# The first head's bits written straight into the score operands, the second head's bits right behind

**Profiler page.** One profiled execution on the slowest core, in us unless ns is written; L12 is line 12 of the kernel. 1 busy time (PEld: TensorE's weight loads), 2 busy tenths in 40 slices (PEclk: granted clock), 3 DMA queues, 4 the chain that ended last, 5 costly groups with the idle time before them and its releaser, 6 DMA issues.

```text
span 779.2 us, 11744 instructions
## 1 busy us (share of the span) xinstructions
PE 756.5 (97%) x3712; PEld 637.0 (82%) x3712; DVE 436.3 (56%) x757; ACT 355.2 (46%) x701; POOL 321.9 (41%) x267
## 2 busy tenths in 40 slices
PE   4999999999999999999999999999999999999998
PEld 2788888888888888888888888888888888888886
DVE  1999999999997565335343577763222321222213
ACT  2889889889886333334233333342212222121212
POOL 4789889889899996000000165660000000000000
PEclk8999999999999999999999999999999999999999
DMA  5533523523222333000000032220000100010001
GB/s 195 178 111 107 163 76 107 163 76 107 82 81 68 127 131 109 0 1 1 0 1 1 0 109 89 100 82 1 0 1 1 54 0 0 0 54 1 1 0 55
DMA packets 17871, 47.35 MB, mean 61 GB/s; under 512 B 2289, under 2 KB 4465, under 8 KB 17841
## 3 DMA queue, kind: packets, MB, share of 16 engines
q1 hardware_dynamic: 17840, 46.94, 18.6%
HBM read 38.87 MB, written 3.15 MB: 54 GB/s over the span
## 4 chain that ended last, share of the span: by engine, by line
PE 73%; DVE 9%; issue 5%; POOL 5%; ACT 4%; DMA 2%; SPq 1%; DVEq 0%; POOLq 0%; ACTq 0%
PE ps L575 28%; PE ps L498 28%; PE ps L475 5%; DVE g_raw L815 5%; PE ps L489 5%; PE ps L461 2%; PE ps L464 2%; PE ps L432 2%; POOL probs L355 2%; DVE g_mid L812 1%; POOL k_b L340 1%; ACT g_mid L697 1%; ACT g_hi L703 1%; ACT probs L621 1%; DMA k_raw<-kk 1%
## 5 line engine op out<-in xcount | busy, mean ns | idle before, releaser
L498 PE MATMUL ps<-x_hi,w 128*128 128x512 f32 (+1 forms) x768 | 252.1, 390 | 0.0
L823 DVE TENSOR_TENSOR g_lo<-g_raw,g_hi 128x512 fp32r<-128x512 f32 x96 | 70.2, 731 | 244.6 <-ACT g_hi L703 244.6
L703 ACT ACTIVATE g_hi<-g_raw 128x512 fp32r<-128x512 f32 x96 | 60.7, 632 | 289.8 <-PE ps L575 228.0
L498 PEld LDWEIGHTS ps<-x_hi,w 128*128 128x128 f32 x768 | 144.1, 188 | 29.6
L498 PE MATMUL ps<-x_lo,w 128*128 128x512 f32 (+1 forms) x384 | 149.4, 389 | 0.0
L575 PE MATMUL ps<-g_hi,w 128*128 128x512 f32 x384 | 125.9, 389 | 0.3 <-DVE g_lo L823 0.3
L575 PE MATMUL ps<-w,g_hi 128*128 128x512 f32 x384 | 118.3, 389 | 0.0
L312 POOL TENSOR_SCALAR w<-stage 128x1024 fp32r<-128x1024 f32 x32 | 38.2, 1194 | 166.9 <-PE ps L575 165.7
L753 DVE TENSOR_TENSOR p_lo<-ps,p_hi 128x384 fp32r<-128x384 f32 x192 | 97.9, 551 | 9.6 <-ACT p_hi L631 7.8
L355 POOL TENSOR_SCALAR probs<-probs,row_inv 128x768 f32<-128x768 f32 x96 | 86.9, 909 | 23.4 <-DVE row_inv L747 23.4
L631 ACT ACTIVATE p_hi<-ps 128x384 fp32r<-128x384 f32 x192 | 84.7, 489 | 24.5 <-PE ps L475 22.5
(11 more groups left out here) (48 smaller groups left out, 902.8 us busy)
## 6 DMA issues: line engine op xcount, KB each, us to landing
stage<-weights SPq DMA_DIRECT2D x32, 512.0 KB, 3.3
qk_raw<-qk SPq DMA_DIRECT2D x16, 384.0 KB, 3.5
q_raw<-qq SPq DMA_DIRECT2D x16, 384.0 KB, 3.1
k_raw<-kk SPq DMA_DIRECT2D x16, 384.0 KB, 3.8
q_a<-q_b SPq DMA_DIRECT2D x16, 192.0 KB
v_raw<-v SPq DMA_DIRECT2D x16, 192.0 KB, 2.4
out<-stage SPq DMA_DIRECT2D x12, 256.0 KB, 2.1
q_b<-bits SPq DMA_DIRECT2D x16, 54.0 KB
```

Source lines behind the costliest of these rows:

```text
L498: last = nc.tensor.matmul(ps[:, f % H_BANKS, :], w[:, f, wp, k * P:(k + 1) * P], xs[:, k, bass.ds(t * TOK, TOK)], start=(k == 0 and wp == ...
L703: nc.scalar.activation(g_hi[:, slot, :], g_raw[:, slot, :], ACT.Copy).then_inc(g_hi_ready, 1)
L823: nc.vector.tensor_tensor(g_lo[:, slot, :], g_raw[:, slot, :], g_hi[:, slot, :].bitcast(F32), ALU.subtract).then_inc(g_split, 1)
```

**Starting point.**

| what | value |
|---|---|
| device time, median of 3 runs | 781.04 us (781.0 to 781.43) |
| the profiled execution's own time | 781.19 us |
| its span in the trace | 779.2 us |
| TensorE (PE) matmul busy | 756.5 us, 97% |
| VectorE (DVE) busy | 436.3 us, 56% |
| ScalarE (ACT) busy | 355.2 us, 46% |
| GpSimd (POOL) busy | 321.9 us, 41% |
| mean granted TensorE clock | 0.996 |

**Task.**

```python
# q, k, v: (2, 8, 768, 64); proj: (64, 6)
q_bits = (np.einsum('bhsd,dk->bhsk', q, proj) > 0)
k_bits = (np.einsum('bhsd,dk->bhsk', k, proj) > 0)
mask = bucket(q_bits)[..., :, None] == bucket(k_bits)[..., None, :]
scores = np.where(mask, q @ k.T / 8, -1e9)
x = softmax(scores) @ v                         # as (1536, 512)
h = x @ w_in;   g = where(h >= 1, h, where(h <= -1, 0, (h + 1)**2 / 4));  x = g @ w_out
h = x @ w_in2;  g = h - tanh(h);                                          return g @ w_out2
```

**Change tried.** For the first head of the first pair the bit products of q and k are made alone, in banks 4 and 5 and with their 18 rows each at rows 0 and 32; VectorE thresholds them straight into `q_b` and `k_b`. ScalarE writes the high part of q into `q_a` and again its first 64 rows into `q_b`, VectorE subtracts the lower 64 rows of `q_a` in place, and GpSimd makes k's low part. The second head's bit products go to banks 6 and 7 at once behind the first's; its bits are still copied by DMA, its high q is made in `q_a` and copied to `q_b`, and GpSimd makes its low parts ahead of its loop. The input of the first bit product is loaded from ScalarE's queue, and the loads are put in another order. The first pair is taken out of SyncE's loop.

```diff
--- before.py
+++ after.py
@@ -41,7 +41,9 @@
 MROWS = 3 * NBITS
 HROWS = 2 * MROWS
 BROWS = D + MROWS
-MCOLS = 4 * HROWS + 2
+KCOL = 32
+FIRST = 4 * HROWS + 2
+MCOLS = FIRST + KCOL + MROWS + 2
 LINE = 128
 
 KC = DM // P
@@ -102,7 +104,9 @@
         ident = sb("ident", [P, P])
         mask_s = sb("mask_s", [P, 2 * LINE])
         proj_s = mask_s[:, 0:4 * HROWS].rearrange("p (s r) -> p s r", s=2)
-        row_const = mask_s[:, 4 * HROWS:MCOLS]
+        row_const = mask_s[:, 4 * HROWS:FIRST]
+        first_proj = mask_s[:, FIRST:FIRST + KCOL + MROWS]
+        k_const = mask_s[:, FIRST + KCOL + MROWS:MCOLS]
 
 
         with ExitStack() as att:
@@ -158,7 +162,13 @@
         q_scaled = sem("q_scaled")
         q_hi_ready = sem("q_hi_ready")
         k_hi_ready = sem("k_hi_ready")
+        first_qk_loaded = sem("first_qk_loaded")
+        first_bits = sem("first_bits")
+        first_q_hi = sem("first_q_hi")
         first_k_split = sem("first_k_split")
+        second_q_hi = sem("second_q_hi")
+        second_q_low = sem("second_q_low")
+        first_rows = sem("first_rows")
         qk_split = sem("qk_split")
         v_hi = sem("v_hi")
         v_split = sem("v_split")
@@ -245,26 +255,31 @@
                                  bits[row:row + MROWS, :].bitcast(F32)).then_inc(rows_copied[s], 16)
 
             sp.dma_start(mask_s[:, 0:MCOLS], mask_consts[:, :]).then_inc(const_loaded, 16)
-            load_pair(0)
             load_qk(0, 0)
+            sp.dma_start(qk_raw[:, 1, :], qk[1, :, :]).then_inc(pair_loaded, 16)
             load_qk(1, 1)
-            sp.wait_ge(qk_split, 1)
-            copy_q_hi(0)
-            sp.wait_ge(bits_ready, 2)
-            copy_bits(0)
             load_v(0, 0)
             load_v(1, 1)
+            sp.wait_ge(qk_split, 1)
+            sp.wait_ge(first_k_split, 1)
+            sp.wait_ge(first_q_hi, 1)
+            load_qk(2, 0)
             sp.wait_ge(bits_product, 2)
             load_pair(1)
-            sp.wait_ge(first_k_split, 1)
-            load_qk(2, 0)
 
             def pair(p):
                 last = isinstance(p, int) and p == PAIRS - 1
                 before = isinstance(p, int) and p == PAIRS - 2
-                sp.wait_ge(qk_split, 2 * p + 2)
-                copy_q_hi(1)
-                copy_bits(1)
+                if isinstance(p, int) and p == 0:
+                    sp.wait_ge(bits_ready, 2)
+                    copy_bits(1)
+                    sp.wait_ge(second_q_hi, 1)
+                    sp.dma_start(q_b[0:D, 1, :].bitcast(F32), q_a[0:D, 1, :].bitcast(F32)).then_inc(rows_copied[1], 16)
+                    sp.wait_ge(qk_split, 2)
+                else:
+                    sp.wait_ge(qk_split, 2 * p + 2)
+                    copy_q_hi(1)
+                    copy_bits(1)
                 if last:
                     return
                 load_qk(2 * p + 3, 1)
@@ -282,7 +297,8 @@
                 sp.wait_ge(v_split, 2 * p + 2)
                 load_v(2 * p + 3, 1)
 
-            with sp.Fori(0, PAIRS - 2) as p:
+            pair(0)
+            with sp.Fori(1, PAIRS - 2) as p:
                 pair(p)
             pair(PAIRS - 2)
             pair(PAIRS - 1)
@@ -370,16 +386,21 @@
                 pool.tensor_tensor(w[:, slot, 1, :], stage[:, i, :], w[:, slot, 0, :].bitcast(F32),
                                    ALU.subtract).then_inc(w_ready, 1)
 
+            def low_k(s):
+
+                return pool.tensor_tensor(k_b[0:D, s, :], k_raw[0:D, s, :], k_a[0:D, s, :].bitcast(F32), ALU.subtract)
+
             def pair(p, drain=False):
                 last = isinstance(p, int) and p == PAIRS - 1
+                first = isinstance(p, int) and p == 0
                 for n in range(PT_TILES):
                     old = trailing(p, n, SCALE_LAG)
                     if old and not (drain and n >= SCALE_LAG):
                         normalise(*old)
                     if not drain:
-                        if n == 0:
+                        if n == 0 and not first:
                             split_q(p, 1, PT_TILES * p)
-                        if n == 1:
+                        if n == 1 and not first:
                             split_k(p, 1)
                         if n == 3:
                             split_v(p, 0)
@@ -402,9 +423,21 @@
 
 
             scale_q(0, 0)
-            pool.wait_ge(q_hi_ready, 1)
-            low_q(0).then_inc(qk_split, 1)
+            pool.wait_ge(k_hi_ready, 1)
+            low_k(0).then_inc(first_k_split, 1)
+            pool.wait_ge(first_k_split, 1)
             scale_q(0, 1)
+            pool.wait_ge(q_scaled, 2)
+            pool_round(q_a[:, 1, :], q_raw[:, 1, :]).then_inc(second_q_hi, 1)
+            pool.wait_ge(second_q_hi, 1)
+            pool.tensor_tensor(q_a[D:P, 1, :], q_raw[D:P, 1, :], q_a[D:P, 1, :].bitcast(F32), ALU.subtract)\
+                .then_inc(second_q_low, 1)
+            pool.wait_ge(qk_split, 1)
+            pool.sem_inc(q_hi_ready, 1)
+            pool.wait_ge(second_q_low, 1)
+            pool.wait_ge(k_hi_ready, 2)
+            low_k(1).then_inc(qk_split, 1)
+            pool.wait_ge(qk_split, 2)
             pair(0)
             with pool.Fori(1, PAIRS - 1) as p:
                 pair(p)
@@ -427,11 +460,23 @@
         def _(pe):
             def bit_products(p, c):
 
-                pe.wait_ge(pair_loaded, 32 * (p + 1))
+                pe.wait_ge(pair_loaded, 32 * p + 16)
                 for s in range(2):
                     last = nc.tensor.matmul(score_bank(BITS_TURN[c])[0:2 * HROWS, 0, :], proj_s[:, s, :],
                                             qk_raw[:, s, c * HALF:(c + 1) * HALF], start=(s == 0), stop=(s == 1))
                 last.then_inc(bits_product, 1)
+
+            def first_products(c):
+
+                pe.wait_ge(first_qk_loaded, 16)
+                nc.tensor.matmul(ps[0:KCOL + MROWS, PT0 + c, 0:HALF], first_proj, qk_raw[:, 0, c * HALF:(c + 1) * HALF],
+                                 start=True, stop=True).then_inc(first_bits, 1)
+
+            def second_products(c):
+
+                pe.wait_ge(pair_loaded, 16)
+                nc.tensor.matmul(ps[0:2 * HROWS, PV0 + c, 0:HALF], proj_s[:, 1, :], qk_raw[:, 1, c * HALF:(c + 1) * HALF],
+                                 start=True, stop=True).then_inc(bits_product, 1)
 
             def bank_free(p, turn):
 
@@ -454,7 +499,10 @@
                     pe.wait_ge(qk_split, 2 * p + s + 1)
                     if isinstance(p, int) and p == 0 and s == 0:
                         pe.wait_ge(first_k_split, 1)
-                    pe.wait_ge(rows_copied[s], 48 * (p + 1))
+                        pe.wait_ge(first_q_hi, 1)
+                        pe.wait_ge(first_rows, 4)
+                    else:
+                        pe.wait_ge(rows_copied[s], 48 * (p + s))
                 bank_free(p, turn)
                 q = slice(i * P, (i + 1) * P)
                 for c in range(2):
@@ -532,8 +580,10 @@
                             bit_products(p + 1, c)
 
             pe.wait_ge(const_loaded, 16)
-            bit_products(0, 0)
-            bit_products(0, 1)
+            first_products(0)
+            first_products(1)
+            second_products(0)
+            second_products(1)
             pe.wait_ge(ident_ready, 1)
             pair(0)
             with pe.Fori(1, PAIRS - 1) as p:
@@ -675,9 +725,11 @@
                             round_k(p + 1, 0, PT_TILES * p + QT)
                         exponent(p, n)
 
+            act.dma_start(qk_raw[:, 0, :], qk[0, :, :]).then_inc(first_qk_loaded, 16)
             round_k(0, 0, 0)
             act.wait_ge(q_scaled, 1)
-            nc.scalar.activation(q_b[:, 0, :], q_raw[:, 0, :], ACT.Copy).then_inc(q_hi_ready, 1)
+            nc.scalar.activation(q_a[:, 0, :], q_raw[:, 0, :], ACT.Copy).then_inc(q_hi_ready, 1)
+            nc.scalar.activation(q_b[0:D, 0, :], q_raw[0:D, 0, :], ACT.Copy).then_inc(first_q_hi, 1)
             pair(0)
             with act.Fori(1, PAIRS - 1) as p:
                 pair(p)
@@ -728,6 +780,21 @@
                 wait_from(dve, rows_copied[1], 48 * p)
                 nr = 2 * HROWS
                 nc.vector.tensor_scalar(bits[:, c * HALF:(c + 1) * HALF], score_bank(BITS_TURN[c])[0:nr, 0, :],
+                                        row_const[0:nr, 0:1], row_const[0:nr, 1:2], ALU.is_gt, ALU.mult)\
+                    .then_inc(bits_ready, 1)
+
+            def first_threshold(dst, row, consts, c):
+
+                dve.wait_ge(first_bits, c + 1)
+                nc.vector.tensor_scalar(dst[D:D + MROWS, 0, c * HALF:(c + 1) * HALF],
+                                        ps[row:row + MROWS, PT0 + c, 0:HALF], consts[row:row + MROWS, 0:1],
+                                        consts[row:row + MROWS, 1:2], ALU.is_gt, ALU.mult).then_inc(first_rows, 1)
+
+            def second_threshold(c):
+
+                dve.wait_ge(bits_product, c + 1)
+                nr = 2 * HROWS
```

(20 more changed lines are left out.)

**Outcome.** New time over old: 0.9923, so faster.

The changed kernel takes 775.01 us (median of 4 runs, 774.46 to 776.09) beside 781.02 us for the kernel before: ratio 0.9923, 95% interval 0.9911 to 0.9935, so 6.0 us less. The profiled execution took 774.66 us, its span is 772.9 us instead of 779.2.

What follows compares the result with a forecast made beforehand. TensorE was taken as the later limit, so an earlier first score moves everything behind it: 5.2 us from the start plus about 0.5 from the clock, sum 5.7, giving 775.4 us, 8 times in 10 between 773.6 and 777.8.

Steps and rivals of the forecast that it cites:

- The start of the scores: First pair's first score: predicted to start near 11.0 us instead of 16.2, 5.2 us less.
- VectorE's four thresholds and its subtraction: Ahead of the first score: thresholds of 0.68 us each end about 9.6 if the first product starts at 5.5, subtraction at 11.0.
- The second head's products in the pause: Ahead of the first score: TensorE does the second head's two products, 2.7 us of the 5.36, from about 8 to 11.
- The clock: First scores, before at granted clock 0.50: without TensorE's pause, about 0.5 us more if the clock rises with the work's start.
- The way to a slower end: Second head's row copies queue behind four 384 KB loads, GpSimd's chain delays the first normalisation: over 7 us lost, 783 us.
- The fear that the input on ScalarE's queue would wait for its table load: At the kernel's start: the milder slowing case, the bit input comes behind ScalarE's table load, costing 1 us.

**Why the prediction was right, and where the numbers under it were not.**

The main cause of the measured outcome: the first score waits no more for three DMA copies and for a first head whose inputs came behind other loads. It starts at 10.5 us instead of 16.2, and since TensorE is busy 105.05 of 108.00 us in the attention's later stretch, with the change and without, the head start lasts to the end. The kernel takes 775.01 us instead of 781.02 (ratio 0.9923, 0.9911 to 0.9935); the forecast was 775.4.

- **The start of the scores.** Forecast 11.0 us, 5.2 us earlier; measured 10.47, 5.8 us earlier. That VectorE's four thresholds and its subtraction set the start was right: the chain of waits is VectorE's alone from 6.5 to 12.5 us. They ended earlier than forecast for two reasons. The first bit product started at 4.92 us instead of the assumed 5.5, so the thresholds were done at 9.3 instead of 9.6. And the subtraction took 1.02 us instead of the 1.34 of a row of the kernel before. That row was no price of a subtraction: it began while GpSimd was still subtracting and waited for it, as the new one did for 0.2 us, and each ended 0.8 us behind GpSimd's. The first head's q and k were there at 6.8 us (7.1 was the estimate), but they were not what the start waited for.
- **Each part was needed.** With only the bits copied by DMA again the kernel took 778.46 us (first score at 12.7 us), with only the high part of q copied 778.19 us (12.1), with only the old order of the loads 777.87 us (12.3). Each alone takes back 1.5 to 3.3 us, depending on the part and on which of the changed kernel's two medians (6.0 and 4.8 us less than the kernel before beside it) it is measured by.
- **The second head's products in the pause.** The prediction placed them there, but gave that place no price. With them behind the first score tile the kernel took 779.01 us, though its first score was as early: TensorE paused 2.8 us ahead of it and then ran at the lower pace, and the products took 2.76 us in front of the second tile, where the later pairs' take 1.45.
- **The clock.** The forecast was that without a pause ahead of the scores the clock rises with the work's start, worth 0.5 us. From the first score to the first transposes it took 6.85 us instead of 7.98, about 1.1 us less, and the granted clock from 16.2 to 21.0 us was 1.00 instead of 0.50. The condition fits the profiles: in the six with a pause under 1 us or none ahead of the scores, these started at full pace; of the seven profiles of altered kernels with a pause of 1.6 to 2.9 us, six had early scores at the lower pace and one had none. It was not tested in the kernel before to the end: the small products of constants that were put into its pause left 2.1 us of it, and it took 781.06 us, as without them.
- **What was lost again.** The head start was 6.9 us at the first transposes and 6.1 us at the third pair's bits. Between the two, the second pair's first score waits 0.34 us for its last copy. With these copies issued sooner the stretch from the second pair's second bit product to the third pair's first took 22.10 us instead of 22.88, and 22.07 in the kernel before, so the late copies account for it, in one profile of each. The prediction had no such term. Its sum is 0.3 us from the measured 6.0 partly by luck: the start and the clock each gave 0.6 us more than forecast, and this took 0.8 us back.
- **What was feared.** The way to a slower end was seen in the right queue, but at the wrong load. The second head's row copies came in time, and GpSimd's chain was done at 15.8 us (17 was forecast) and did not hold up the first normalisation. The second pair's bit input, from the same queue, did not always come in time: in another execution its product waited 1.38 us, the granted clock fell to 0.50, and the execution took 777.80 us instead of 774.66. When the changed kernel was run again, its runs lay up to 3.4 us apart, and their median was 776.79 us. That this wait makes the spread is likely, not shown: the runs without a profile do not tell their wait. None of its runs was above 778.20 us, where the lowest of the kernel before was 780.71. The fear that the input on ScalarE's queue would wait for its table load was empty: it was issued at 0.75 us, the table load came behind it at 1.19.

What stays open: why the same load, issued at the same time, lands in time in one execution and 1.4 us late in another, and how often. In the late one the DMA engines moved 279 GB/s instead of 306 from 11.0 to 16.2 us at the same busy share. The obvious remedy, to issue the second pair's bit inputs ahead of the third head's q and k (their buffer is free at 9.5 us, the others' at 10.4), was not run. Of the versions that were run none was shown to be faster than the changed kernel.

**What to carry to other kernels.**

At the start of a kernel there is nothing to hide behind: count which operand of the first large product comes last, and expect that shortening one chain shows the next (here copies, then VectorE). A head start carries to the end when the engine that limits the rest is the one that starts earlier, but the loads behind the start must move with it, or they become the new wait. And a small operation on VectorE can cost 2 us when GpSimd has just begun a long one that reads SBUF, so compare the order of these two before blaming the piece that was moved, and before taking the length of a VectorE row as its price.

**What the runs showed of the hardware.**

- VectorE waited for GpSimd to finish. A subtraction of 64x768 ended 0.81, 0.82 and 0.83 us behind GpSimd's in three kernels, so that it took 1.34, 1.02 and 1.68 us by when it had begun; one of 64x384 ended 0.41 and 0.42 us behind and took 2.21 and 1.29. Adding a constant to 128x3 numbers took 2.27 us beside a GpSimd subtraction of 2.39, and 0.30 us where it came first.
- TensorE's level after a pause can't be told from the pause alone. With pauses of 1.62 and 2.02 us ahead of the scores these began at full pace (0.59 us) and fell to the lower one 2 us later, with a granted clock of 0.50 and 0.51 from 16.2 to 21.0 us. A wait of 1.38 us in the attention's second pair was followed by 0.50, one of 1.47 us at the same place in another kernel by a product at full pace (1.48 us). The kernel before with its pause partly filled, with 2.1 us left before the scores in both profiles, had 1.00 in one and 0.64 in the other. By the Trainium skill, TensorE: Matmul & The Clock Gate, What's actually happening, the same kernel can have a different number of matmuls at the lower level from run to run; the trace agrees with these two profiles.
- The granted clock reads 1.00 at the very start, where the rows show the lower pace: the first head's bit product took 2.77 us for four parts of 384 columns, and the second head's, with the rise inside it, 1.79 us. With the second head's products behind the first score tile it reads 1.00 from 11.0 to 16.2 us as well, while these four parts took 2.76 us.
